# Output stores of one expert without waits between them, the overflow loop ahead of the last wait, and a second GpSimd drain

## The chip, the core and the metric

The kernel runs on one core of a Trainium2 chip. The metric is the device time of one launch in microseconds (us). Three runs of the kernel before gave 753.13, 756.99 and 752.94 us; their median is 753.13 us.

## What is computed

Attention with a window and a few sink tokens, then a two-layer MLP with squared ReLU, then a mixture of 8 experts with top-2 routing. The part that the change touches is the last one. Cut from the reference:

```python
N, D, E, F = (1536, 512, 8, 1024)
logits = x @ w_gate
noise_scale = np.log1p(np.exp(x @ w_noise))
noisy_logits = logits + noise_scale * noise
top2 = np.argpartition(-noisy_logits, 2, axis=1)[:, :2]
...                                   # softmax over the two: top2_w
out = np.zeros((N, D), dtype=np.float32)
for e in range(E):
    for k in range(2):
        mask = top2[:, k] == e
        h = np.maximum(x[mask] @ w1[e], 0.0)
        out[mask] += top2_w[mask, k, None] * (h @ w2[e])
```

So every token's output row is a sum of two experts' rows.

## The kernel before

**Stages.** Attention runs in 24 batches, the MLP in three groups of 512 tokens, and each group's router work is mixed into the next group. The router scatters each token's row (`x_rows`, with its weights and its token number in extra columns) into a table in device memory, `expert_rows`, with one region for each expert. Then the 8 experts follow, one after the other; the code calls an expert's work "unit u". A unit has 416 rows (`UNIT`) in `UT` = 4 tiles t. Units 1 to 6 are "wide": their rows are cut into four tiles of 104 rows, and their second layer is computed transposed. Units 0 and 7 use tiles of 128 rows at offsets 0, 64, 192 and 288 (`ROWS_OFF`), so that tile 1 overlaps tile 0 by 64 rows and tile 3 overlaps tile 2 by 32; in an overlap the weight of the later tile is set to zero by the mask `own`, and the row adds zeros to a token that the earlier tile also writes. If an expert has more than 416 rows, an overflow loop of up to `OVER` = 7 iterations follows on each engine, and each iteration does its work only if `j < over`.

**One result tile.** TensorE (PE) fills a bank of PSUM (`layer2_tile`, or `layer2_chunk` and `output_T` in a wide unit). ScalarE (ACT) scales it by the routing weight into `y_sb` (`result_out` L739, `rows_result` L755) and adds one to the semaphore `e_y`. `y_sb` has two buffers, taken by t % 2, so ACT first waits until the store before the last has landed (L738, L754). GpSimd (POOL) then issues `store`, L556, an indirect DMA that adds the tile's rows to `out` at the token numbers in `meta_tok`. Each store adds 16 to `y_stored` when it has landed.

**Order on POOL.** POOL issues the 24 scatters (L544), then 32 stores, in program order. In the loop at L561 it waits for `e_y` and `e_meta`, issues the store, and then waits for that store to land (L567) before it goes on. Behind the last store's wait it reads the number of overflow iterations from `tables` (L569), runs the loop (L570, L571) and leaves the block. The block's end (L97) has a drain on each engine and then a barrier over all engines, with which the program ends.

**Order on the other engines.** VectorE (DVE) makes the low halves of the split weights (`split_lo`, L1094) and inputs (`input_lo`, L1132) for unit u + 1 while PE is in layer 2 of unit u, and between them runs `unit_meta` twice (L1140, L1142), which fills `meta_w` and `meta_tok`; before it, it waits until all stores of the units before u have landed (L1214). PE starts a unit when the low half of all four input tiles is there (`e_xT_lo`, L1545). SyncE (SP) issues the plain loads and stores in one row: after attention the second half of the MLP's weights, then 13 zero stores that clear `out` (L391), then empty rows into `expert_rows`, and then it waits for the MLP to come to its last group (L400).

## Time and profile before

| | |
|---|---|
| median of three runs | 753.13 us |
| profiled execution's own span | 749.1 us |
| instructions in the trace | 12401 |
| PE busy | 707.0 us (94%) |
| DVE busy | 308.5 us (41%) |
| ACT busy | 286.7 us (38%) |
| POOL busy | 115.6 us (15%) |
| PE's share of the chain that ended last | 89% |
| 32 output stores on POOL, L556 | 51.6 us busy, mean 1614 ns |

The span runs from the first to the last instruction of the profiled execution, and the run time contains some microseconds more on either side of it. A store's busy time is the time in which POOL makes its descriptors; the data land later. PE is busy nearly all the time, so two kinds of places matter: those where PE stands still, and what comes after PE's last matmul. The drain and the branches belong to POOL's sequencer ("POOLq"), which is not counted as busy.

### The profile page before, as it was taken

Reading aid. Unit: us, or ns where it says so; the run is one execution under the profiler, and the core shown is the slowest. Engines: PE = TensorE matmul, PEld = TensorE weight load, DVE = VectorE, ACT = ScalarE, POOL = GpSimd, SP = SyncE. Lnnn points to the kernel's source line nnn. Section 1 sums busy time; section 2 is a strip of 40 time slices with the busy share of each in tenths; the row PEclk is TensorE's granted clock in tenths of the full one; section 3 lists DMA queues with packets and bytes.
Section 4 is the critical chain, followed back from the end, with each engine's and each line's share of the span. In section 5 each row is a group of like instructions: output and inputs, shape, how many; then the busy total and the mean of one; then the engine's idle time right before and its main releaser. Section 6 shows DMA issues by size and latency. Waiting matters only on the chain.

```text
span 749.1 us, 12401 instructions
## 1 busy us (share of the span) xinstructions
PE 707.0 (94%) x4940; PEld 626.2 (84%) x4940; DVE 308.5 (41%) x728; ACT 286.7 (38%) x557; POOL 115.6 (15%) x124
## 2 busy tenths in 40 slices
PE   4998979999999999999998799999999999999991
PEld 3887858888788887888878699999999999999981
DVE  3887743622312533125654146532535342516200
ACT  3776742512222323223432144435344443435310
POOL 4077000000000040000501302002020102021221
PEclk9999999999999999999997899999999999999996
DMA  8698439800000020005334517273645546361232
GB/s 240 223 295 286 140 103 391 290 1 0 1 1 0 2 116 0 0 0 196 143 118 169 168 18 205 95 262 56 217 91 172 144 114 204 109 208 24 27 49 29
DMA packets 39378, 91.88 MB, mean 123 GB/s; under 512 B 6680, under 2 KB 6680, under 8 KB 39320
## 3 DMA queue, kind: packets, MB, share of 16 engines
q1 hardware_dynamic: 32504, 77.42, 30.1%
q0 software_dynamic: 6528, 13.66, 9.1%
q8 instruction: 39, 0.64, 0.4%
q14 instruction: 19, 0.16, 0.1%
q10 hardware_dynamic: 288, 0.00, 0.0%
HBM read 67.03 MB, written 24.03 MB: 122 GB/s over the span
## 4 chain that ended last, share of the span: by engine, by line
PE 89%; DMA 2%; ACT 2%; issue 2%; DVE 2%; POOL 1%; ACTq 0%; SPq 0%; DVEq 0%; POOLq 0%
PE ps L1453 20%; PE ps L1374 18%; PE ps L1313 17%; PE ps L1484 15%; PE ps L1468 5%; PE ps L1253 3%; PE ps L1285 3%; PE ps L1441 2%; PE ps L1266 2%; PE ps L1496 1%; ACT s_probs L602 1%; PE ps L1267 1%; DMA lens_raw<-window 1%; PE ps L1391 1%; PE ps L1297 1%
## 5 line engine op out<-in xcount | busy, mean ns | idle before, releaser
L556 POOL DMA_INDIRECT out<-y_sb,meta_tok x32 | 51.6, 1614 | 268.1 <-ACT y_sb L755 188.9
L1148 DVE SCALAR_TENSOR_TENSOR hT_lo<-ps,hT_hi 128x416 fp32r<-128x416 f32 (+2 forms) x64 | 37.1, 590 | 135.5 <-ACT hT_hi L728 135.4
L1094 DVE TENSOR_TENSOR w_lo<-w_raw,w_hi 128x2048 fp32r<-128x2048 f32 x36 | 82.5, 2291 | 21.3 <-ACT w_hi L688 21.1
L865 DVE SCALAR_TENSOR_TENSOR g_sb<-ps,g_sb 128x512 f32<-128x512 f32 x48 | 33.2, 692 | 121.0 <-ACT g_sb L622 119.8
L622 ACT ACTIVATE g_sb<-ps 128x512 f32<-128x512 f32 x48 | 28.7, 598 | 141.5 <-PE ps L1313 141.5
L1374 PE MATMUL ps<-w_hi,gT_hi 128*128 128x512 f32 x192 | 77.6, 404 | 4.3 <-DVE gT_lo L871 4.3
L1374 PE MATMUL ps<-w_lo,gT_hi 128*128 128x512 f32 x192 | 76.8, 400 | 0.0
L1374 PE MATMUL ps<-w_hi,gT_lo 128*128 128x512 f32 x192 | 76.6, 399 | 0.0
L544 POOL DMA_INDIRECT expert_rows<-x_rows,slots_i x24 | 26.9, 1120 | 314.2 <-DVE slots_i L1084 307.8
L1484 PE MATMUL ps<-hT_hi,w_hi 128*128 128x416 f32 x192 | 69.6, 363 | 0.0
L688 ACT ACTIVATE w_hi<-w_raw 128x2048 fp32r<-128x2048 f32 x36 | 69.0, 1917 | 0.0
L1453 PE MATMUL ps<-xgT_hi,w_hi 128*128 128x416 f32 (+2 forms) x288 | 65.3, 350 | 3.5 <-DVE hT_lo L1148 3.5
L1484 PE MATMUL ps<-hT_lo,w_hi 128*128 128x416 f32 x192 | 67.5, 352 | 0.0
L1484 PE MATMUL ps<-hT_hi,w_lo 128*128 128x416 f32 x192 | 67.4, 351 | 0.0
L728 ACT ACTIVATE hT_hi<-ps 128x416 fp32r<-128x416 f32 (+2 forms) x64 | 32.5, 517 | 87.4 <-PE ps L1453 87.4
L1453 PE MATMUL ps<-xgT_lo,w_hi 128*128 128x416 f32 (+2 forms) x288 | 62.6, 340 | 0.0
L1453 PE MATMUL ps<-xgT_hi,w_lo 128*128 128x416 f32 (+2 forms) x288 | 62.3, 339 | 0.0
L1453 PEld LDWEIGHTS ps<-xgT_hi,w_hi 128*128 128x128 f32 x288 | 50.4, 196 | 4.3 <-DVE hT_lo L1148 3.6
L1313 PE MATMUL ps<-xT_hi,w_hi 128*128 (+1 forms) x192 | 53.5, 400 | 0.0
L1453 PEld LDWEIGHTS ps<-xgT_lo,w_hi 128*128 128x128 f32 x288 | 51.9, 195 | 0.4
L602 ACT ACTIVATE s_probs<-s_probs,s_min 128x208 f32<-128x208 f32 x96 | 43.8, 456 | 21.3 <-DVE s_min L855 21.3
L1453 PEld LDWEIGHTS ps<-xgT_hi,w_lo 128*128 128x128 f32 x288 | 51.6, 194 | 0.4
(173 smaller groups left out, 1230.5 us busy)
## 6 DMA issues: line engine op xcount, KB each, us to landing
w_raw<-w SPq DMA_DIRECT2D x32, 1024.0 KB, 9.7
v_sb<-v SPq DMA_DIRECT2D x8, 832.0 KB, 4.8
expert_rows<-pad_rows SPq DMA_DIRECT2D x24, 262.0 KB, 5.6
xg<-expert_rows SPq DMA_DIRECT2D x24, 212.9 KB
w_raw<-w_in SPq DMA_DIRECT2D x4, 1024.0 KB, 9.0
w_raw<-w_out SPq DMA_DIRECT2D x4, 1024.0 KB, 10.4
vt_sb<-v_tail SPq DMA_DIRECT2D x8, 480.0 KB, 7.4
k_sb<-kT SPq DMA_DIRECT2D x8, 456.0 KB, 10.1
```

The costliest lines, as they stand in the source:

```text
L556: pool.indirect_dma_start(out=out, out_offset=bass.IndirectOffsetOnAxis(ap=meta_tok[0:rows, s, t:t + 1], axis=0), in_=y_sb[0:rows, n % 2, ...
L602: act.activation(a, a, ACT.Exp, bias=s_min[:, buf, u:u + 1], scale=-1.0, accum_out=s_sum[:, buf, u:u + 1]).then_inc(s_exp, 1)
L688: act.activation(piece(w_hi, s, i), piece(w_raw, s, i), ACT.Copy).then_inc(w_hi_done, 1)
L728: act.activation(hT_hi[:, fs[0]:fs[-1] + 1, cols], ps[:, H_BANKS[i % 3], 0:len(fs) * n].rearrange("p (f s) -> p f s", s=n), ACT.Relu).then ...
L865: dve.scalar_tensor_tensor(g_sb[:, b, :], ps[:, 4 + b, :], 0.0, g_sb[:, b, :], ALU.max, ALU.mult).then_inc(m_sq, 1)
L1094: dve.tensor_tensor(piece(w_lo, s, i), piece(w_raw, s, i), piece(w_hi, s, i).bitcast(F32), ALU.subtract).then_inc(ready, 1)
L1148: dve.scalar_tensor_tensor(hT_lo[:, fs[0]:fs[-1] + 1, cols], ps[:, H_BANKS[i % 3], 0:len(fs) * n].rearrange("p (f s) -> p f s", s=n), 0.0, ...
L1313: m = pe.matmul(ps[:, 4 + b, :], w[:, s, l1_cols(c, fl * P, P)], x[:, c, bass.ds(g * GROUP, GROUP)], start=(i == 0 and c == 0), stop=(i == ...
L1374: m = pe.matmul(ps[:, tt, :], a[:, b, tt * P:(tt + 1) * P], w[:, s, l2_cols(fl)], start=(f == 0 and i == 0), stop=(f == FC1 - 1 and i == 2))
L1453: m = pe.matmul(ps[:, H_BANKS[i % 3], at * n:(at + 1) * n], w[:, slot, l1_cols(c, f * P, P)], x[:, c, cols], start=(k == 0 and c == 0), st ...
L1468: m = pe.matmul(ps[:, Y_BANKS[t % 2], :], a[:, f, rows_of(t)], w[:, slot, l2_cols(f)], start=(f == 0 and k == 0), stop=(f == HALF_F - 1 an ...
L1484: m = pe.matmul(ps[:, Y_BANKS[c % 2], 0:UNIT], w[:, slot, at:at + P], a[:, f, :], start=(f == 0 and k == 0), stop=(f == HALF_F - 1 and k = ...
```

## The change

- `y_stored` becomes two semaphores, for even and odd tiles. POOL no longer waits after each store; it waits once ahead of each unit for all stores of the units before (`all_stored`). ACT's wait for its buffer of `y_sb` stays, now on the semaphore of its parity. The wait of DVE ahead of `unit_meta` stays, on both semaphores.
- Stores of one unit can now be in flight together, so they must not name the same row of `out`. Rows without weight (overlaps and empty rows) are sent to spare rows of `out` behind the tokens, 128 for each tile. `out` grows from 1664 to 2048 rows (16 zero stores in place of 13), POOL makes the table `spare` with one more iota, and `unit_meta` has five instructions in place of two.
- POOL reads the number of overflow iterations ahead of the last unit, and the overflow loop runs ahead of the wait for the last unit's stores.
- Ahead of the last unit's stores, behind the wait for all earlier ones, POOL executes one more `drain`.

```diff
+UT_ROWS = 4 * P
...
-CAP = N_TOK + P
+CAP = N_TOK + UT_ROWS
...
+        def stored_before(u, t):
+            return 16 * (UT // 2) * u + 16 * (t // 2)
...
+            pool.iota(spare[:, :], [[P, UT]], base=N_TOK, channel_multiplier=1, allow_small_or_imprecise_dtypes=True)
...
-                                        bounds_check=CAP - 1).then_inc(y_stored, 16)
+                                        bounds_check=CAP - 1).then_inc(y_stored[t % 2], 16)
+            def all_stored(u):
+                for slot in y_stored:
+                    pool.wait_ge(slot, stored_before(u, 0))
+            def read_overflow():
+                pool.wait_ge(tables_ready, 1)
+                return pool.value_load(tables[0:1, T_ALL:T_ALL + 1], min_val=0, max_val=OVER)
             for u in range(N_EXP):
+                if u == N_EXP - 1:
+                    over = read_overflow()
+                if u > 0:
+                    all_stored(u)
+                if u == N_EXP - 1:
+                    pool.drain()
                 for t in range(UT):
                     n = UT * u + t
                     pool.wait_ge(e_y, n + 1)
                     pool.wait_ge(e_meta, 4 * u + 2 * (t // 2) + 2)
                     store(u, n, u % 2, t)
-                    pool.wait_ge(y_stored, 16 * (n + 1))
-            pool.wait_ge(tables_ready, 1)
-            over = pool.value_load(tables[0:1, T_ALL:T_ALL + 1], min_val=0, max_val=OVER)
             with pool.Fori(0, OVER) as j:
                 with pool.If(j < over):
...
+            all_stored(N_EXP)
...
-                    act.wait_ge(y_stored, 16 * (n - 1))
+                    act.wait_ge(y_stored[t % 2], stored_before(u, t))
...
-                dve.tensor_copy(meta_tok[r, s, ts].unsqueeze(2), xg[r, ts, COL_TOK:COL_TOK + 1]).then_inc(e_meta, 1)
+                tok = xg[r, ts, COL_TOK:COL_TOK + 1].rearrange("p t a -> p (t a)")
+                dve.scalar_tensor_tensor(meta_own[r, s, ts], tok, float(N_TOK), mine, ALU.is_lt, ALU.mult).then_inc(e_own, 1)
+                dve.tensor_tensor(meta_off[r, s, ts], tok, spare[r, ts], ALU.subtract).then_inc(e_own, 1)
+                dve.wait_ge(e_own, n + 2)
+                dve.tensor_tensor(meta_off[r, s, ts], meta_off[r, s, ts], meta_own[r, s, ts], ALU.mult).then_inc(e_own, 1)
+                dve.wait_ge(e_own, n + 3)
+                dve.tensor_tensor(meta_tok[r, s, ts], meta_off[r, s, ts], spare[r, ts], ALU.add).then_inc(e_meta, 1)
...
-                            dve.wait_ge(y_stored, 16 * UT * u)
+                            for slot in y_stored:
+                                dve.wait_ge(slot, stored_before(u, 0))
```

POOL's program from the first output store to the first iteration of the overflow loop, before (L556 is the store, L569 the read of the number of iterations, L570 and L571 the loop; waits that stand ahead of an instruction are printed with it):

```order
L556 DMA out<-y_sb,meta_tok 1664x512 [waits e_meta,e_y,out_zeroed]
L556 DMA out<-y_sb,meta_tok 1664x512 [waits e_meta,e_y,y_stored] x31
L569 TENSOR_LOAD tables [waits tables_ready,y_stored]
L569 ISA x2
L570 UNCONDITIONAL_BRANCH
L571 COMPARE_AND_BRANCH
```

The same in the change from the sixth unit on, with the end of the block as its last row (L567 is the store, L579 the read, L594 and L595 the loop; a drain is not printed in this view, it stands ahead of the last unit's first store):

```order
L567 DMA out<-y_sb,meta_tok 2048x512 [waits e_y,e_meta,y_stored1,y_stored0]
L567 DMA out<-y_sb,meta_tok 2048x512 [waits e_meta,e_y] x3
L579 TENSOR_LOAD tables [waits tables_ready]
L579 ISA x2
L567 DMA out<-y_sb,meta_tok 2048x512 [waits y_stored1,y_stored0,e_meta,e_y]
...
L594 UNCONDITIONAL_BRANCH
L595 COMPARE_AND_BRANCH
...
L98 UNCONDITIONAL_BRANCH [waits y_stored1,y_stored0]
```

The read moved ahead of the last four stores, and the last wait for `y_stored` moved from ahead of the loop to behind it.

DVE's program around the first `unit_meta` of a wide unit, before (L1132 and L1094 prepare the next unit's inputs and weights):

```order
L1094 TENSOR_TENSOR w_lo<-w_raw,w_hi 128x2048 [waits w_piece0,w_hi_done]
L1132 TENSOR_TENSOR xgT_lo<-ps,xgT_hi 128x4x104 [waits e_xT_hi]
L1140 TENSOR_TENSOR meta_w<-xg,ones 104x2 [waits xg_in,y_stored]
L1142 CAST meta_tok<-xg 104x2
L1094 TENSOR_TENSOR w_lo<-w_raw,w_hi 128x2048 [waits w_piece1,w_hi_done]
```

The same in the change:

```order
L1123 TENSOR_TENSOR w_lo<-w_raw,w_hi 128x2048 [waits w_piece0,w_hi_done]
L1161 TENSOR_TENSOR xgT_lo<-ps,xgT_hi 128x4x104 [waits e_xT_hi]
L1169 TENSOR_TENSOR meta_w<-xg,ones 104x2 [waits xg_in,y_stored1,y_stored0]
L1173 SCALAR_TENSOR_TENSOR meta_own<-xg,ones 104x2
L1174 TENSOR_TENSOR meta_off<-xg,spare 104x2
L1176 TENSOR_TENSOR meta_off<-meta_off,meta_own 104x2 [waits e_own]
L1178 TENSOR_TENSOR meta_tok<-meta_off,spare 104x2 [waits e_own]
L1123 TENSOR_TENSOR w_lo<-w_raw,w_hi 128x2048 [waits w_piece1,w_hi_done]
```

The cast has become four small instructions, of which two wait for the ones ahead of them.

## Rows read from the trace of the kernel before

**Rows 1.** Busy time by stretch: start:end, length, busy us of each engine (instructions)
```profile
455.00:711.00 256.00, 256.00 (x1440) 251.36 (x1439) 104.14 (x143) 108.32 (x152) 38.23 (x24) 1.00 0.49 141
734.00:749.00 15.00, 0.00 (x0) 0.00 (x0) 0.00 (x0) 0.05 (x1) 1.55 (x1) 0.61 0.17 24
```

**Rows 2.** Chain that ended last, its last long pieces: start us, us, what
```profile
730.66 4.39 DMA out<-y_sb,meta_tok
...
735.82 1.55 POOL out L556
```

**Rows 3.** Timeline of POOL, last expert's four stores: start us, busy us [idle before <-releaser]
```profile
719.63 1.58 POOL L556 DMA_INDIRECT out<-y_sb,meta_tok  x1 [3.89 <-DMA out<-y_sb,meta_tok]
725.18 1.57 POOL L556 DMA_INDIRECT out<-y_sb,meta_tok  x1 [3.96 <-DMA out<-y_sb,meta_tok]
730.66 1.57 POOL L556 DMA_INDIRECT out<-y_sb,meta_tok  x1 [3.91 <-DMA out<-y_sb,meta_tok]
735.82 1.55 POOL L556 DMA_INDIRECT out<-y_sb,meta_tok  x1 [3.59 <-DMA out<-y_sb,meta_tok]
```

**Rows 4.** Timeline of ACT, last tile of unit 6, first and last of unit 7
```profile
707.93 0.69 ACT L755 ACTIVATE y_sb<-ps,meta_w 104x512 f32<-104x512 f32 x1 [1.34 <-DMA out<-y_sb,meta_tok]
...
716.64 0.69 ACT L739 ACTIVATE y_sb<-ps,meta_w 128x512 f32<-128x512 f32 x1 [5.05 <-PE ps L1468]
...
733.37 0.69 ACT L739 ACTIVATE y_sb<-ps,meta_w 128x512 f32<-128x512 f32 x1 [4.89 <-PE ps L1468]
```

**Rows 5.** Timelines of ACT and POOL, a store of unit 0 that waited for ACT
```profile
431.39 0.69 ACT L739 ACTIVATE y_sb<-ps,meta_w 128x512 f32<-128x512 f32 x1 [5.94 <-PE ps L1468]
...
432.93 1.58 POOL L556 DMA_INDIRECT out<-y_sb,meta_tok  x1 [10.72 <-ACT y_sb L739]
```

**Rows 6.** Instructions by line (sequencers): xcount: ns min/median/max, first to last start
```profile
L569 POOLq TENSOR_LOAD <-tables x1: 322/322/322, 740.5 to 740.5; - x1
...
L570 POOLq MOVE  x8: 29/29/38, 741.1 to 743.8; - x8
L570 POOLq ALU_OP  x7: 32/32/53, 741.4 to 744.1; - x7
...
L97 ACTq DRAIN  x1: 8/8/8, 737.3 to 737.3; - x1
L97 POOLq DRAIN  x1: 4642/4642/4642, 744.2 to 744.2; - x1
...
L1580 POOLq DRAIN  x1: 199/199/199, 0.4 to 0.4; - x1
```

**Rows 7.** Output stores (L556), all 32: from issue to landing
```profile
DMA to landing us min/median/max: 4.4/4.7/9.1
```

**Rows 8.** Waits for output stores, ACT's and DVE's: us in total, times, longest
```profile
ACT y_sb L755 <- DMA out<-y_sb,meta_tok: 35.3, 11, 4.6
...
DVE meta_w L1140 <- DMA out<-y_sb,meta_tok: 22.9, 5, 4.9
```

**Rows 9.** Timeline of DVE, router and units 0 and 1
```profile
394.86 0.18 DVE L1008 TENSOR_SCALAR r_t<-r_u 128x32 f32<-128x32 f32 x1 [2.35 <-ACT r_u L674]
...
405.20 0.76 DVE L1075 TENSOR_TENSOR run_count<-run_count,ps 128x8 f32<-128x8 f32 x4 [2.70 <-PE ps L1400]
...
434.64 0.62 DVE L1148 SCALAR_TENSOR_TENSOR hT_lo<-ps,hT_hi 128x448 fp32r<-128x448 f32 x1 [8.46 <-ACT hT_hi L728]
...
451.14 2.29 DVE L1094 TENSOR_TENSOR w_lo<-w_raw,w_hi 128x2048 fp32r<-128x2048 f32 x1 [0.62 <-ACT w_hi L688]
453.35 0.58 DVE L1132 TENSOR_TENSOR xgT_lo<-ps,xgT_hi 128x416 fp32r<-128x416 f32 x1
```

**Rows 10.** Chain that ended last, PE's start of unit 1
```profile
454.70 18.19 PE ps L1453 x96
```

**Rows 11.** Waits of SP and POOL that cover the added work: us in total, times, longest
```profile
SPq L400 <- PE ps L1374: 201.2, 1, 201.2
...
POOL w_hi L529 <- DMA w_raw<-w_in: 31.0, 2, 27.1
```

More of the change, by code:

```diff
@@ L130, in build @@
         own = mem.place("own", [P, UT], F32)
+        spare = mem.place("spare", [P, UT], F32)
         meta_w = mem.place("meta_w", [P, 2, UT], F32)
@@ L200, in build @@
         y_sb = exp.place("y_sb", [P, 2, DM], F32)
+        meta_own = exp.place("meta_own", [P, 2, UT], F32)
+        meta_off = exp.place("meta_off", [P, 2, UT], F32)
         sums = Memory(nc, mlp.at, mlp.end)
@@ L247, in build @@
         e_l1, e_h_hi, e_h_lo = sem("e_l1"), sem("e_h_hi"), sem("e_h_lo")
-        e_l2, e_y, y_stored = sem("e_l2"), sem("e_y"), sem("y_stored")
+        e_l2, e_y = sem("e_l2"), sem("e_y")
+        y_stored, e_own = [sem("y_stored0"), sem("y_stored1")], sem("e_own")
         e_yT, e_yrows = sem("e_yT"), sem("e_yrows")
@@ L566, in _ @@
                     store(u, n, u % 2, t)
-                    pool.wait_ge(y_stored, 16 * (n + 1))
-            pool.wait_ge(tables_ready, 1)
-            over = pool.value_load(tables[0:1, T_ALL:T_ALL + 1], min_val=0, max_val=OVER)
             with pool.Fori(0, OVER) as j:
                 with pool.If(j < over):
+                    u = j + N_EXP
+                    for slot in y_stored:
+                        pool.wait_ge(slot, stored_before(u, 0))
+                        carry(pool)
                     for t in range(UT):
@@ L574, in _ @@
                         carry(pool)
-                        store(j + N_EXP, t, 0, t)
-                        pool.wait_ge(y_stored, 16 * UT * j + 16 * (UT * N_EXP + t + 1))
+                        store(u, t, 0, t)
+                    for slot in y_stored:
+                        pool.wait_ge(slot, stored_before(u + 1, 0))
                         carry(pool)
+            all_stored(N_EXP)
         @block.scalar
@@ L749, in rows_result @@
             def rows_result(u, s, t):
-                n = UT * u + t
                 act.wait_ge(e_yrows, yT_count(u) + t + 1)
                 act.wait_ge(e_meta, 4 * u + 2 * (t // 2) + 2)
-                act.wait_ge(y_stored, 16 * (n - 1))
+                act.wait_ge(y_stored[t % 2], stored_before(u, t))
                 act.activation(y_sb[0:PART, t % 2, :], ps[0:PART, X_BANKS[t % 2], :], ACT.Copy,
@@ L1141, in unit_meta @@
                                   ALU.mult).then_inc(e_meta, 1)
-                dve.tensor_copy(meta_tok[r, s, ts].unsqueeze(2), xg[r, ts, COL_TOK:COL_TOK + 1]).then_inc(e_meta, 1)
+                n = 6 * u + 3 * half
+                tok = xg[r, ts, COL_TOK:COL_TOK + 1].rearrange("p t a -> p (t a)")
[5 more added lines that the diff above has]
+                dve.tensor_tensor(meta_tok[r, s, ts], meta_off[r, s, ts], spare[r, ts], ALU.add).then_inc(e_meta, 1)
             def hidden_lo(u, use):
@@ L1212, in _ @@
                         if t % 2:
-                            dve.wait_ge(y_stored, 16 * UT * u)
+                            for slot in y_stored:
+                                dve.wait_ge(slot, stored_before(u, 0))
                             unit_meta(u + 1, (u + 1) % 2, u + 1, t // 2, 64 * (u + 2))
@@ L1226, in _ @@
                         input_lo(u, t)
-                    dve.wait_ge(y_stored, 16 * UT * j + 16 * UT * N_EXP)
-                    carry(dve)
+                    for slot in y_stored:
+                        dve.wait_ge(slot, stored_before(u, 0))
+                        carry(dve)
                     for half in range(2):
```

## The prediction

> **What bounds the kernel now.** I read the busy time by stretch first, then the chain of work that ended last, then the last expert on POOL, ACT and the sequencers. From 455 to 711 us PE is busy in every one of 256 us [rows 1]. Nothing that makes DVE, ACT or POOL faster in that stretch can shorten it, however long they wait there for stores (ACT 35.3 us, DVE 22.9 us in total [rows 8]); PE does not wait for them. From 734 us on, PE does nothing [rows 1], and 15 us are left. The chain ends there: the landing of the third store of unit 7, and the fourth store behind it [rows 2]. The rows of the sequencers show what follows [rows 6]: the read of the overflow count at 740.5, the moment at which the last store has landed; the loop's first instruction at 741.1 and its last at 744.1; then POOL's drain at 744.2, which takes 4.64 us. ACT's drain started at 737.3 [rows 6], so the other engines are not what the end waits for. The rest, 749.1 - 744.2 - 4.64 = 0.26 us, is the barrier. So the 15 us are, in order: last store late and landing, read and loop, drain. The change touches all of them.
>
> The profiled execution's span is 749.1 us and the median is 753.13; I keep the 4.0 us between them as it is.
>
> **Stores without waits.** In unit 7 ACT makes a tile about every 5.6 us (716.64 to 733.37 for three steps [rows 4]), and the stores run every 5.2 to 5.6 us [rows 3], each starting when the one before has landed. Their rate is PE's anyway; what the waits cost is a backlog that came from unit 6. A store that waits only for ACT starts 432.93 - (431.39 + 0.69) = 0.85 us after ACT's end [rows 5]. The last tile is ready at 733.37 + 0.69 = 734.06 [rows 4], so its store can start at 734.91 in place of 735.82 [rows 3]: 0.91 us gained. ACT's wait for its buffer does not come back in unit 7, since a store lands after 4.7 us [rows 7] and its buffer is wanted again after two tiles, 11 us. From its start to the read behind its landing the last store took 740.5 - 735.82 = 4.68 us. In the change the third store starts about 5.6 us ahead of it and has landed, so the last one is as alone as before: landed at 734.91 + 4.68 = 739.59.
>
> **Read and loop.** The read has moved ahead of unit 7, where POOL waits for stores in any case. The loop takes 744.2 - 741.1 = 3.1 us [rows 6] and now lies between the last store's issue and the wait for its landing. If POOL's sequencer goes on only after the store's 1.55 us [rows 3], it starts at 736.46 and is done at 739.56, just inside the landing at 739.59; if it goes on at once, 1.5 us earlier. So the drain starts at about 739.6 in place of 744.2. That is 4.6 us, of which 0.9 are the backlog and 3.7 the read and the loop. If this cover were gone, the 3.1 us would come back.
>
> **The drain.** This is the uncertain term. The trace has two drains on POOL: 0.199 us at the program's start, ahead of any indirect DMA, and 4.642 us at the end, behind 24 scatters and 32 stores, 3.7 us after the last of them had landed [rows 6]. It cannot be a wait for data. Nor is it a long tail of the last store: in unit 7 POOL starts a store every 5.2 to 5.6 us [rows 3], while the drain ends 744.2 + 4.64 - 735.82 = 13.0 us after the start of the last one. So it is work that these DMAs have left, done at the drain. If it grows with their number, 4.64 / 56 = 0.08 us for each, the early drain takes over 52 of the 56, and four are left: 0.33 us for the last drain. From below it is bounded by 0.2 us, the drain with nothing behind it; from above by 4.64 us. I take 0.33, near the lower row, since all that tells the two rows apart is the DMAs that lie between a drain and the one ahead of it. Gain 4.3 us, bounds 0 and 4.4.
>
> The early drain costs nothing, by this cover. It starts when unit 6's last store has landed. That tile's ACT waited 1.34 us for a store, at 707.93 [rows 4]; without the wait the store starts at 706.59 + 0.69 + 0.85 = 708.1 and has landed at 712.8. Unit 7's first store is due at 716.64 + 0.69 + 0.85 = 718.2 [rows 4]: 5.4 us for a drain of at most 4.64. If it ended later, the first two stores would follow late, 1.9 us apart, and only when the second lands after 733.37 does ACT's last tile wait for its buffer: 733.37 - 4.7 - 1.9 = 726.8, a drain of 14 us.
>
> **DVE.** 16 calls of `unit_meta` have three more instructions each, two of them held by the one ahead. Held small instructions follow at about 0.2 us (four in 0.76 us [rows 9]), so a call grows by 0.2 to 0.6 us; I take 0.5. Expert 0's two calls are followed by idle times of 2.35 and 8.46 us [rows 9]. The tightest place is the start of unit 1: behind the first call for it DVE idles 0.62 us ahead of a weight split at 451.14, the last low half ends at 453.35 + 0.58 = 453.93 [rows 9], and PE needs it at 454.70 [rows 10]. 0.62 + 0.77 = 1.39 us of slack hold 0.6. In the later units up to 4.9 us of waiting for stores [rows 8] go away in the same place, since these now land earlier. On the path: 0. `meta_tok` also releases SP's loads of the rows for the unit after, which so come up to 0.6 us later; PE wants these only in the second layer of the next unit, behind a first layer of 18 us [rows 10].
>
> **Zero stores and iota.** Three more zero stores stand in SP's row ahead of a wait of 201.2 us [rows 11], and one small iota on POOL ahead of a wait of up to 27.1 us for weights [rows 11]. 0.
>
> **Sum.** 739.6 + 0.33 + 0.26 = 740.2 us of span, and 4.0 outside it: 744.2 us, 1.2% less than 753.13.
>
> **Rivals.**
>
> The last drain stays as long: a drain behind indirect DMAs has a fixed price, however many they are. For it speaks that the trace has only one such drain, so that a number of DMAs and the mere presence of one cannot be told apart; against it, that the start's drain behind other POOL work is short. Time: 739.6 + 4.64 + 0.26 + 4.0 = 748.5 us. The Trainium skill (GPSIMD Engine Reference, section 2.1, Instruction dispatch) has a rule of this kind: the first call of freshly loaded code on GpSimd pays about 6 us that no instruction in the profile shows. By it, if the stores made POOL load the drain's code anew, the last drain would cost about 6 us and the time would be some 750 us, an estimate from that page; no run here shows a load, and the trace's 4.64 us is shorter [rows 6].
>
> The drain shrinks by part, a fixed share beside a share for each DMA: halfway, 2.5 us, time 746.4 us.
>
> The drain is a wait that ends at a set time after the last landing. It ended 744.2 + 4.64 - 740.5 = 8.3 us behind it; then hiding the loop only lengthens the drain, and the backlog's 0.9 us is all that stays: 752.2 us, no change. For it: the early drain and the last one each have four stores close ahead. Against it: a wait for nothing that the transfers still do.
>
> Slower: the early drain itself is long, and POOL stands in it when unit 7's stores are due. It loses from 14 us on, one for one. To end slower than before by over 0.5%, 3.8 us, it must eat the 8.9 us of gain too, so it must take more than 14 + 8.9 + 3.8 = 27 us, for which no row speaks (longest 4.64 [rows 6]).
>
> That the change does not do what it says: the stores stay in a row because two buffers of `y_sb` and PE's rate pace them. For unit 7 this is so, and is in the sum already (0.91 us, not four waits).
>
> **How the numbers follow.** Chances: shrunk drain (744.2) 0.58; part (746.4) 0.12; fixed drain (748.5) 0.16; set time (752.2) 0.08; slower 0.06, from the long drain and what I have not seen. The range runs from a drain of 0.2 us and a little less of landing, 743.6, to the fixed drain, 748.9, and holds 0.86. About 0.5%, 3.8 us, is what a measurement here can tell from no change; 749.4 is that bound. The fixed drain lies 0.9 us below it, and I count three quarters of it as faster: 0.58 + 0.12 + 0.12 = 0.82 faster, 0.12 same, 0.06 slower.
>
> **What would show it.** In the new profile: unit 7's last store about 0.85 us after ACT's end; the loop's instructions ahead of the last store's landing; two long-or-short drains in POOL's sequencer, the early one of some 4.3 us ahead of the first store of unit 7 and the last one under 0.5 us. An early and a last drain of 4.6 us each would be the fixed price; a last drain that ends 8.3 us behind the landing, the set time. PE must stay busy without a gap from unit 1 on; a gap at unit 1's start would show DVE's price to be over 1.39 us. The forecast is wrong if the last drain stays over 2 us.

## The result, and the profile after

The changed kernel takes 740.28 us (median of four runs, 739.54 to 740.57), the kernel before 753.04 us beside it. The ratio is 0.9833, with a 95% interval of 0.9804 to 0.9863. So it is faster by 1.7%, some 12.6 us. The prediction was 744.2 us with a range of 743.6 to 748.9: the sign is right, the size is not, and the time lies 3.3 us below the range. The profiled execution ran 740.18 us with a span of 738.4.

**The end.** POOL's timeline for unit 7's four stores in the kernel after (start us, busy us, then in brackets the idle time ahead and what ended it; to be read against [rows 3]):

```profile
716.57 1.58 POOL L567 DMA_INDIRECT out<-y_sb,meta_tok  x1 [8.70 <-issue]
721.81 1.56 POOL L567 DMA_INDIRECT out<-y_sb,meta_tok  x1 [3.65 <-ACT y_sb L769]
727.36 1.56 POOL L567 DMA_INDIRECT out<-y_sb,meta_tok  x1 [3.98 <-ACT y_sb L769]
732.94 1.55 POOL L567 DMA_INDIRECT out<-y_sb,meta_tok  x1 [4.01 <-ACT y_sb L769]
```

And ACT's last tile there:

```profile
731.47 0.69 ACT L769 ACTIVATE y_sb<-ps,meta_w 128x512 f32<-128x512 f32 x1 [4.89 <-PE ps L1506]
```

Before, every one of these stores waited for a DMA; now the last three wait for ACT, and the last one starts 732.94 - (731.47 + 0.69) = 0.78 us after ACT's end. It was 1.76 us before [rows 3, 4].

Instructions of the sequencers in the kernel after, by line (xcount: ns min/median/max, first to last start us), against [rows 6]. L579 is the read, L594 the loop, L588 the early drain, L98 the end of the block:

```profile
L579 POOLq TENSOR_LOAD <-tables x1: 741/741/741, 706.0 to 706.0; - x1
...
L588 POOLq DRAIN  x1: 4315/4315/4315, 711.4 to 711.4; - x1
...
L594 POOLq MOVE  x8: 29/29/38, 732.7 to 735.5; - x8
L594 POOLq ALU_OP  x7: 32/32/53, 733.0 to 735.7; - x7
...
L98 POOLq DRAIN  x1: 369/369/369, 737.8 to 737.8; - x1
```

The loop runs from 732.7 to 735.7 while the last store is under way. It begins even ahead of the store's own start at 732.94, so POOL's sequencer does not wait for the 1.55 us of the store, a point that the prediction had left open. The last drain starts at 737.8, when that store has landed (4.9 us after its start), and takes 0.369 us in place of 4.642. The early drain takes 4.315 us and is over at 715.7; the first store of unit 7 starts at 716.57.

**The rest.** Waits for output stores in the kernel after (us in total, times, longest), against [rows 8]: ACT's have more than halved, and DVE has none left.

```profile
ACT y_sb L784 <- DMA out<-y_sb,meta_tok: 15.9, 9, 3.3
```

And TensorE's own pace. One row from the busy time by stretch for each kernel (start:end, length, busy us and instructions of PE, PEld, DVE, ACT and POOL, granted clock, DMA share, GB/s), from the third `g_sb` of the MLP on ACT to the 48th and last, the same work with the same 1185 matmul records in both. Before:

```profile
118.89:381.62 262.73, 262.36 (x1185) 213.35 (x1184) 97.12 (x182) 81.86 (x120) 19.18 (x16) 1.00 0.19 72
```

After:

```profile
119.81:379.80 259.99, 259.53 (x1185) 212.92 (x1184) 96.82 (x182) 81.79 (x120) 20.09 (x16) 1.00 0.21 77
```

The same matmuls end 2.74 us sooner, at a granted clock of 1.00 (the level of 2.4 GHz) in both, though the change does not touch the MLP. The experts are quicker too. From the first `hT_hi` of unit 1 to that of unit 7 on ACT's timeline, before:

```profile
457.01 0.52 ACT L728 ACTIVATE hT_hi<-ps 128x416 fp32r<-128x416 f32 x1 [1.59 <-PE ps L1453]
...
693.39 0.52 ACT L728 ACTIVATE hT_hi<-ps 128x416 fp32r<-128x416 f32 x1 [1.76 <-PE ps L1453]
```

After:

```profile
456.31 0.52 ACT L758 ACTIVATE hT_hi<-ps 128x416 fp32r<-128x416 f32 x1 [1.53 <-PE ps L1491]
...
691.58 0.52 ACT L758 ACTIVATE hT_hi<-ps 128x416 fp32r<-128x416 f32 x1 [1.77 <-PE ps L1491]
```

That is 236.38 us and 235.27 us: 1.11 us less. Together 3.85 us that no step of the prediction has. What the change does to TensorE's operands in these stages is to take 64 bytes of each SBUF partition for `spare` (16 bytes, rounded up to 64), ahead of `g_sb`, `gT_hi`, `gT_lo`, `x_rows` and `xgT_lo`, so that these tiles lie 64 bytes further. The small router tables and `yT` behind them move too. `w_hi`, `w_lo`, `xT_hi` and `xT_lo` stay.

ACT's last tile comes only 1.9 us sooner in the second profile (731.47 against 733.37). The other 2 us went into two stretches that differ between executions of any kernel: up to the third `g_sb` (118.89 and 119.81 us), and from the MLP's end to unit 1 (75.39 and 76.51 us). The kernel before, run once more, took 119.34 and 76.37 us there.

### The profile page after: what moved, and what is told of

Read it like the earlier page. It is cut to its first block, busy times and chain, and to the rows that moved or that the text cites. A ratio compares the mean times of both kernels' runs of the same rounds, so it can differ in the third digit from the quotient of the medians.

```text
span 738.4 us, 12462 instructions
## 1 busy us (share of the span) xinstructions
PE 704.0 (95%) x4940; PEld 625.5 (85%) x4940; DVE 315.0 (43%) x776; ACT 287.3 (39%) x557; POOL 116.9 (16%) x125
## 4 chain that ended last, share of the span: by engine, by line
PE 89%; ACT 4%; DVE 2%; issue 2%; DMA 2%; POOL 1%; ACTq 0%; SPq 0%; DVEq 0%; POOLq 0%
PE ps L1491 20%; PE ps L1412 17%; PE ps L1351 17%; PE ps L1522 15%; PE ps L1506 5%; PE ps L1291 3%; PE ps L1323 3%; ACT s_probs L632 2%; PE ps L1479 2%; PE ps L1304 1%; PE ps L1534 1%; PE ps L1305 1%; PE ps L1429 1%; DMA lens_raw<-window 1%; PE ps L1423 1%
## 5 line engine op out<-in xcount | busy, mean ns | idle before, releaser
L567 POOL DMA_INDIRECT out<-y_sb,meta_tok x32 | 52.1, 1627 | 265.4 <-ACT y_sb L784 169.8
L1412 PE MATMUL ps<-w_hi,gT_lo 128*128 128x512 f32 x192 | 75.1, 391 | 0.0
```

Source lines behind the costliest of these rows:

```text
L567: pool.indirect_dma_start(out=out, out_offset=bass.IndirectOffsetOnAxis(ap=meta_tok[0:rows, s, t:t + 1], axis=0), in_=y_sb[0:rows, n % 2, ...
L1412: m = pe.matmul(ps[:, tt, :], a[:, b, tt * P:(tt + 1) * P], w[:, s, l2_cols(fl)], start=(f == 0 and i == 0), stop=(f == FC1 - 1 and i == 2))
```

## The experiments

Two questions: is each term of the predicted sum (drain 4.3, loop and read 3.7, backlog 0.9 us) what it was said to be, and where do the further 3.9 us come from? Times are medians; a ratio is to the kernel before on the same chip, with its 95% interval. One per mille of the time is 0.75 us. "More than the change" means the difference of two such ratios on 753 us; it is uncertain by about 3 us either way, so the sizes of the terms are read from the traces.

### The parts one at a time

**No early drain.** The change without its extra drain:

```diff
-                if u == N_EXP - 1:
-                    pool.drain()
```

> The change without its early drain, all else as in the change. Theory (the drain's work grows with the number of indirect DMAs since the drain ahead of it; the change's two drains took 4.32 us for 52 of them and 0.37 us for 4): the last drain covers all 56 and takes 4.6 us again, the span grows by 4.3 us and the time too, to about 744.5 us. Rival (a drain is short because the read and the loop are no longer between the landing and the drain, or because the stores go out in another rhythm): the last drain stays under 1 us and the time at 740.3 us. Second question, the 2.1 us by which the time outside the span shrank (4.0 before, 1.8 in the change): if the early drain does that, it is back near 4 us here and the time is 746.6; if not, it stays at 1.8.

Measured: 744.63 us, ratio 0.9888 [0.9853, 0.9923], that is 4.1 us more than the change. Its last drain, as a sequencer row:

```profile
L98 POOLq DRAIN  x1: 4642/4642/4642, 739.2 to 739.2; - x1
```

4642 ns again, to the nanosecond the drain of before [rows 6]. The early drain is what shortens the last one, and the drain's price does not depend on whether the last four stores wait for each other.

**The loop behind the last wait.** The change with a wait for all stores ahead of the overflow loop:

```diff
+            all_stored(N_EXP)
             with pool.Fori(0, OVER) as j:
```

> The change, but the wait for the last unit's stores stands ahead of the overflow loop again (the read of its count stays early). Theory: the loop's 3.1 us stand between landing and last drain again: 743.4 us, last drain 0.37 us as in the change. Rival (the last drain is a wait to a set time behind the last landing): the drain shortens by as much as the loop takes, no change in time: 740.3 us.

Measured: 743.70 us, ratio 0.9881 [0.9849, 0.9912]: 3.6 us more than the change. The last drain is as short as in the change, so it does not end at a set time behind the landing:

```profile
L98 POOLq DRAIN  x1: 369/369/369, 741.3 to 741.3; - x1
```

It starts 8.2 us after the last store (733.12), in the change 4.9. The loop's cover is worth about its length, 3.3 us in the traces.

**Stores in a row.** The change with a wait behind each store, as in the kernel before:

```diff
                     store(u, n, u % 2, t)
+                    if n < UT * N_EXP - 1:
+                        pool.wait_ge(y_stored[t % 2], stored_before(u, t) + 16)
```

> The change, but each store again waits for the one ahead to land, the last one's landing excepted, so that the overflow loop still runs under it. Theory (the serial stores only left a backlog): the last store starts about 0.8 us after a landing and some 0.9 us later than in the change; the time is 741.2 us, ACT and DVE wait for stores as before, PE does not. Rival (PE's last matmul came 1.9 us earlier because stores land earlier): PE ends 1.9 us later here and the time is 743 us.

Measured: 747.44 us, ratio 0.9932 [0.9913, 0.9951], 7.5 us more than the change. I had expected about one. POOL's timeline shows why, from the last store of unit 6 on (the early drain in it is 4315 ns at 719.0, as in every kernel that has it there):

```profile
713.74 1.60 POOL L567 DMA_INDIRECT out<-y_sb,meta_tok  x1 [4.09 <-DMA out<-y_sb,meta_tok]
724.23 1.58 POOL L567 DMA_INDIRECT out<-y_sb,meta_tok  x1 [8.89 <-issue]
730.02 1.56 POOL L567 DMA_INDIRECT out<-y_sb,meta_tok  x1 [4.20 <-ACT y_sb L771]
735.66 1.56 POOL L567 DMA_INDIRECT out<-y_sb,meta_tok  x1 [4.08 <-DMA out<-y_sb,meta_tok]
741.03 1.55 POOL L567 DMA_INDIRECT out<-y_sb,meta_tok  x1 [3.81 <-DMA out<-y_sb,meta_tok]
```

Unit 6's last store starts 5.7 us behind its ACT tile, which ended at 708.02. So the early drain begins late, and unit 7's first store starts 7.9 us behind its own tile (ACT's end at 716.32); in the change that is 1.15 us (716.57 against 714.73 + 0.69). A chain of stores that each wait for the one before runs every 5.4 to 5.8 us. PE makes a tile every 5.58 us (unit 7's tiles on ACT in the change: 714.73, 720.31, 725.89, 731.47), so the chain never catches up, and the lag reaches the end: the last store starts 5.4 us behind its tile. It even holds ACT's tiles, whose buffers come free late. Without that hold the last tile would have been ready at 715.63 + 3 x 5.58 + 0.69 = 733.06; counted from there the last store is 8.0 us late, against 0.78 in the change. ACT's waits for output stores in this kernel, unit 7's tiles (us in total, times, longest):

```profile
ACT y_sb L771 <- DMA out<-y_sb,meta_tok: 12.4, 2, 7.4
```

**The early drain alone.** The kernel before with a drain ahead of unit 7 and nothing else:

```diff
             for u in range(N_EXP):
+                if u == N_EXP - 1:
+                    pool.drain()
```

> The kernel before with one more GpSimd drain ahead of the last unit and nothing else. Theory (work by number): the early drain takes 4.3 us behind unit 6's last landing (which is at about 718.8 us, so the drain ends at about 723 and the first store of unit 7 comes some 3 to 4 us late; the stores then catch up by PE's pace or not quite, up to 1 us late at the end), the last drain 0.37 us: 753.0 - 4.3 = 748.8 us, up to 749.8 with the backlog. Rival (a fixed price for a drain behind indirect DMAs): last drain 4.6 us, no change, 753 us or up to 754. If the early drain alone shrinks the time outside the span by 2.1 us, 746.7.

Measured: 753.11 us, ratio 1.0006 [0.9984, 1.0027]: nothing gained. The drains, as sequencer rows, have the lengths of those in the change:

```profile
L563 POOLq DRAIN  x1: 4315/4315/4315, 722.8 to 722.8; - x1
...
L97 POOLq DRAIN  x1: 369/369/369, 753.5 to 753.5; - x1
```

What the last drain loses, the early one puts in front of a chain without slack: the first store of unit 7 starts at 728.03 and the last one at 745.02, 5.65 us behind an ACT tile that ended at 739.37. This is the same lag as in the run above. (The profiled execution took 755.91 us, more than the median.) So an early drain pays only if the stores behind it can close up.

**The free stores alone.** The change without the early drain, and with read and loop behind the last wait:

```diff
-                if u == N_EXP - 1:
-                    over = read_overflow()
...
-                if u == N_EXP - 1:
-                    pool.drain()
...
+            all_stored(N_EXP)
+            over = read_overflow()
```

> The stores without waits alone (two semaphores, spare rows, longer metadata), without the early drain, and with the read and the loop behind the last wait as in the kernel before. Prediction's term (a backlog of 0.9 us in unit 7): 752.1 us. Theory now (the backlog is larger in most executions, since the stores of before come slower than PE's tiles): about 753.0 - 2.5 = 750.5 us, or 749 if PE's end is earlier too. Last drain 4.64 us.

Measured: 747.44 us, ratio 0.9939 [0.9916, 0.9962], a gain of 4.6 us where the backlog explains 0.9, and a lower time than any that I had expected. It has `spare` in the same place as the change; with the 3.6 us that the place turns out to be worth (below), 1.0 is left for the stores.

**The kernel before once more**, to see whether 0.9 us is the usual backlog or was small in one execution.

> The kernel before itself, another execution with its trace. The time outside the span was taken as 4.0 us from a span and a median of different executions; in the runs with both it is 1.8 us. Theory (the profiled execution of before was simply a quick one, by about 2 us, because its eight stores of units 6 and 7, each waiting for the one ahead, came every 5.45 us where other kernels with serial stores show 5.6 to 5.7): here the time outside the span is 1.8 us again, the stores come every 5.6 us or more, and the last one starts over 1.5 us behind PE's due time in place of 0.9. Rival (the difference lies in PE): the last store comes about 0.9 us late and PE's last matmul ends some 2 us later, near 735.4 us. The time is 753 us either way.

Measured: 752.46 us, ratio 1.0003, and in its profile the last store starts at 737.41 behind an ACT tile that ended at 734.83 + 0.69 = 735.52: 1.9 us, of which 0.8 remain with free stores. The backlog is 1.1 us here and 0.9 in the first profile. So the missing time is not in the stores; PE's end must have moved.

### What a drain costs

**The early drain moved ahead of all output stores**, so that 24 scatters lie before it and 32 stores behind it:

```diff
+            pool.drain()
             for u in range(N_EXP):
...
-                if u == N_EXP - 1:
-                    pool.drain()
```

> The change with its early drain moved from the last unit to the place between the 24 scatters and the first output store. Theory (0.082 us for each indirect DMA of either kind since the last drain, and 0.04 us): early drain 24 x 0.082 + 0.04 = 2.0 us, last drain 32 x 0.082 + 0.04 = 2.7 us, time 742.6 us. Rival (the scatters cost less than the accumulating stores, or the work goes by rows): last drain up to 4.6 us, early drain shorter than 2 us. The scatters are still landing when this drain starts: if a drain waits for landing, it takes over 2.9 us.

Measured: 740.47 us (one run, no interval), against 742.6 expected; in this execution ACT's last tile came at 729.39, 2.1 us ahead of the change's, and the drains have the lengths that the time was worked out from. The drains as sequencer rows:

```profile
L582 POOLq DRAIN  x1: 12857/12857/12857, 405.1 to 405.1; - x1
...
L98 POOLq DRAIN  x1: 2671/2671/2671, 735.8 to 735.8; - x1
```

The last drain gives the law, for drains that start when everything has landed. Behind 56 indirect DMAs it takes 4642 ns, behind 52 it takes 4315, behind 32 it takes 2671, and behind 4 it takes 369. All four lie on 0.0822 us for each DMA since the drain before, plus 0.04: 56 x 0.0822 + 0.04 = 4.64; 32 x 0.0822 + 0.04 = 2.67. Scatters and accumulating stores cost the same. By rows (104 in a store of units 1 to 6, else 128) the price would be 0.64 ns a row behind 4 stores and 0.75 ns behind 32, so the number of DMAs fits better. The 0.04 us is not the same everywhere: the drain at the program's start, with no DMA behind it, takes 0.199 [rows 6].

The early drain of this run starts at 405.1, when the last eight scatters have not yet run on POOL, and it outlasts their landing. The last of them, from the chain that ended last (start us, us, what):

```profile
414.20 2.75 DMA expert_rows<-x_rows,slots_i
```

It lands at 416.95, and the drain ends at 418.0. By the law the drain's own work is 24 x 0.0822 + 0.04 = 2.01 of its 12.86 us, but only 1.0 us lies behind the landing. So about half of the work was done before.

**More drains**: two in a row ahead of unit 7, and one between the overflow loop and the last wait:

```diff
                 if u == N_EXP - 1:
                     pool.drain()
+                    pool.drain()
...
+            pool.drain()
             all_stored(N_EXP)
```

> The change with two early drains in a row in place of one, and a third drain between the overflow loop and the wait for the last stores, while the last of them is in flight. Theory (work by number, no wait for landing): second early drain about 0.04 to 0.2 us; the third takes about 0.37 us under the last store's flight; the last drain then takes 0.04 to 0.2 us; the time is 0.2 to 0.3 us lower than the change's, too little to measure. Rival (a drain waits until the data have landed): the third drain takes as long as the last store flies, about 2 us, and the last drain is short all the same. Rival (work only for landed stores): the third drain is short and the last one 0.1 to 0.37 us, no gain.

Measured: 740.65 us, ratio 0.9839 [0.9804, 0.9874], no different from the change. The drains as sequencer rows:

```profile
L588 POOLq DRAIN  x1: 4315/4315/4315, 712.0 to 712.0; - x1
L589 POOLq DRAIN  x1: 40/40/40, 716.4 to 716.4; - x1
...
L608 POOLq DRAIN  x1: 2118/2118/2118, 736.9 to 736.9; - x1
...
L98 POOLq DRAIN  x1: 40/40/40, 739.3 to 739.3; - x1
```

A drain right behind another costs 0.04 us, so the price is neither fixed nor a set time. The third one starts at 736.9, while the last store, started at 734.01, is under way; by the trace that store lands at 738.85. Its own work of 0.37 us would have ended at 737.3, but it ends at 739.05, so it waits for what is in flight. Yet it ends only 0.2 us behind the landing: part of its work was done before, as in the long one of the run above. How a drain divides its work while transfers are under way stays open. From the last landing to the end of the last drain it is 0.5 us here and 0.6 in the change, a gain too small for the times to show.

### Where TensorE's 3.9 us come from

**The kernel before with 64 unused bytes** where the change puts `spare`:

```diff
+        mem.place("unused", [P, UT], F32)
```

> The kernel before with an unused table of 64 bytes in each partition at the place in SBUF where the change puts its table of spare rows; nothing else. In the traces PE's steady MLP step takes 5.55 us in the three executions with the old layout and 5.47 us in every kernel with the new table, one expert 39.66 and 39.53 us; over the program this is some 3 us, the part of the gain that the steps of the forecast do not hold. Theory (the table moves everything behind it, g_sb, gT_hi, gT_lo, x_rows and the experts' low inputs, by 64 bytes, and PE's reads then meet fewer others): step 5.47 us, time about 749.5 us. Rival (the stores, the DVE's metadata or the program's instructions do it): step 5.55 us, no change, 752.5 us.

Measured: 749.21 us, ratio 0.9967 [0.9948, 0.9986], faster by 2.5 us with nothing changed in any instruction. The MLP stretch of above, from its busy time by stretch:

```profile
120.76:380.70 259.94, 259.48 (x1185) 212.93 (x1184) 96.80 (x182) 81.79 (x121) 20.11 (x16) 1.00 0.19 72
```

259.94 us, as in the change. The experts, from the first `hT_hi` of unit 1 to that of unit 7, take 235.28 us, against 235.27 in the change:

```profile
455.96:691.24 235.28, 235.28 (x1330) 231.28 (x1329) 98.28 (x131) 101.74 (x141) 33.43 (x21) 1.00 0.51 150
```

**The change with `spare` elsewhere**, behind the tiles that it had moved, so that every tile that was in the kernel before has its old place:

```diff
-        spare = mem.place("spare", [P, UT], F32)
...
+        spare = mlp.place("spare", [P, UT], F32)
```

> The change with its table of spare rows at another place in SBUF, behind the router's tables, so that g_sb, gT_hi, gT_lo, x_rows and the experts' low inputs stand at the addresses that they have in the kernel before. Theory (layout): the MLP step is 5.55 us again, the time 740.3 + 3 = 743.4 us, which is what the forecast's own steps give from a start of 752.5 to 753. Rival (the stores or the metadata make PE quicker): step 5.47 us, 740.3 us.

Measured: 742.45 us, ratio 0.9881 [0.9855, 0.9906]. The same stretch:

```profile
119.17:381.96 262.79, 262.43 (x1185) 213.37 (x1184) 97.11 (x182) 81.80 (x121) 19.17 (x16) 1.00 0.21 77
```

262.79 us, as before. The experts, although their stores do not wait here, take 236.38 us again:

```profile
456.74:693.12 236.38, 236.38 (x1330) 232.13 (x1329) 105.65 (x169) 102.66 (x141) 33.03 (x21) 1.00 0.50 150
```

Against the change it loses 3.6 us (the difference of the ratios), which fits the 3.85 us read from the two profiles. On the 753.13 us that the prediction went by, 0.9881 is 744.2 us: this is the kernel that the prediction describes.

**Only `gT_hi` and what follows moved.** The kernel before with the 64 bytes between `g_sb` and `gT_hi`:

```diff
+        mlp.place("unused", [P, UT], F32)
```

> The kernel before, with 64 unused bytes per partition placed between g_sb and gT_hi: g_sb stays where it was, gT_hi, gT_lo, x_rows and xgT_lo lie 64 bytes further; nothing else differs. If the place of what TensorE reads (gT_hi, gT_lo, xgT_lo) makes it quicker in the change, the stretch of an expert falls from 39.66 us to 39.53 and that of a steady step (from one g_sb to the next on ScalarE) from 5.55 us to 5.47, as in the kernel before with everything from g_sb on moved. If it is the place of g_sb, which ScalarE and VectorE write and read, the stretches stay at 39.66 and 5.55. The time: about 749.5 us in the first case and 752.5 in the second, which one look does not tell well apart; the stretches do.

Measured: 749.67 us (one run; the kernel before, beside it, 753.29). The same stretch:

```profile
118.23:378.29 260.06, 259.60 (x1185) 213.03 (x1184) 96.82 (x182) 81.83 (x120) 20.09 (x16) 1.00 0.20 75
```

260.06 us: `g_sb` is cleared, and `gT_hi` and what lies behind it are left: `gT_hi` and `gT_lo` in the MLP, `xgT_lo` (at the place of `gT_hi`) in the experts, and the tiles after them, which no run moved alone.

That TensorE reads the moved tiles faster is not all of it. Two of the MLP's forms of matmul in the same stretch, one with `gT_lo` and one that reads only `xT_hi` and `w_hi`, which stayed (busy us, mean ns). The kernel before:

```profile
L1374 PE MATMUL ps<-w_hi,gT_lo 128*128 128x512 f32 x180 | 71.0, 394 | 0.0
...
L1313 PE MATMUL ps<-xT_hi,w_hi 128*128 128x512 f32 x52 | 14.1, 394 | 0.0
```

This run:

```profile
L1375 PE MATMUL ps<-w_hi,gT_lo 128*128 128x512 f32 x180 | 70.0, 389 | 0.0
...
L1314 PE MATMUL ps<-xT_hi,w_hi 128*128 128x512 f32 x52 | 13.9, 389 | 0.0
```

Both forms fall from 394 to 389 ns. A record's end is modelled, but from start to start, too, the matmuls that read `xT_hi` and `xT_lo` fall, from 231.4 to 229.6 ns in the mean. Whatever makes TensorE slower at the old place also reaches matmuls whose own operands did not move.

This run holds something else. Its unit 5 took 40.71 us in place of 39.53. The wait of PE in the view of waits (us in total, times, longest):

```profile
PE ps L1485 <- DVE hT_lo L1149: 0.9, 1, 0.9
```

ACT's timeline there:

```profile
631.49 0.69 ACT L756 ACTIVATE y_sb<-ps,meta_w 104x512 f32<-104x512 f32 x1 [6.14 <-DMA out<-y_sb,meta_tok]
632.07 0.91 ACT L729 ACTIVATE hT_hi<-ps 128x416 fp32r<-128x416 f32 x2
```

ACT stood 6.14 us at a tile whose buffer was still being stored, the `hT_hi` queued behind it came late, DVE's `hT_lo` after it, and PE stood still for 0.90 us. From issue to landing, this run's stores took:

```profile
DMA to landing us min/median/max: 4.5/4.7/8.8
```

Two long landings came in a row, by the trace. The store ahead started at 615.36 and landed 8.8 us later, at 624.14; the store that ACT waited for could not start before that, started at 624.98 and landed 6.4 us later, at 631.38. With serial stores the waits in mid-expert are thus close to PE; the longest in the profile of before was 4.6 us [rows 8]. In the change it is 3.3.

**A further 64 bytes** in the change, to see whether the effect is just old place against any other:

```diff
         spare = mem.place("spare", [P, UT], F32)
+        mem.place("unused", [P, 16], F32)
```

> The change with another 64 bytes unused behind its table of spare rows, so that g_sb and all behind it are moved by 128 bytes in all. Theory (it is the place modulo 128 bytes that counts): step 5.55 us again, 743.4 us. Rival (any other place, or a longer period): 5.47 us or another value; if it is lower, the time falls under 740 us and this beats both kernels.

Measured: 738.22 us, ratio 0.9817 [0.9791, 0.9844]. The same stretch:

```profile
117.61:376.94 259.33, 258.81 (x1185) 212.91 (x1184) 96.60 (x182) 81.86 (x120) 19.99 (x16) 1.00 0.21 78
```

I had expected the old pace to return at 128 bytes. It did not: 259.33 us is a little quicker still. This is the fastest kernel of the study, 13.8 us under the one before by its ratio; that it beats the change itself by 1.2 us is not shown, since the intervals overlap, but the stretch is 0.66 us shorter.

## Where the prediction failed, and what it had right

**The bound.** Right in its main point: PE sets the time up to its last matmul, and what follows it is worth attacking. From the start of ACT's last tile to the end of the span it was 749.1 - 733.37 = 15.7 us and is 738.4 - 731.47 = 6.9 us, a gain of 8.8 us where the prediction's terms add up to 8.9. Wrong in saying that DVE, ACT and POOL cannot matter however long they wait for stores: a wait of 6.14 us on ACT cost PE 0.90 us in one run. And the stretch did become shorter, since PE's own instructions became quicker, which the argument from the other engines' waits does not see.

**The step that failed: "Zero stores and iota" at 0.** The prediction costed `spare` by the one instruction that fills it. Its 64 bytes were not costed at all. They move tiles that PE reads and others behind them, and PE gains 2.74 us in the MLP and 1.11 us in the experts. With the bytes elsewhere, the change gives 744.2 us; with the bytes alone, the kernel before gains 2.5 us. The sum misses 740.28 by 3.9 us, which is the size of this term. That its kernel without the place came out at 744.2 to the tenth is luck, with intervals of some 2 us. By the ratios of the runs the terms are 1.0 us (stores), 4.1 (drain), 3.6 (loop) and 3.6 (place), 12.3 in all, where the change gains 12.6; each of the four is uncertain by about 3 us, and the traces give 1.0, 4.3, 3.8 (with the read) and 3.9. No rival had the place, and so the lower end of the range, set by a drain of 0.2 us, was too high.

**Stores without waits: 0.91 us.** The last store gained 1.76 - 0.78 = 0.98 us on ACT. Right as a size in the sum, but incomplete as an explanation. It is the price of the waits in the kernel before. Once the early drain is there, the same waits cost 7.5 us, since a lag does not heal when the chain runs at PE's pace. The prediction's "the first two stores would follow late, 1.9 us apart" could hold for free stores only; no run here had free stores behind a drain long enough to test it. So the parts do not add: the drain alone gives nothing, the stores alone 1, both together 5.4, with the early read (some 0.5 us) in it (the run with the loop behind the last wait, 9.0 us, less 3.6 for the place).

**Read and loop: 3.7 us.** Right. Three microseconds of loop now lie inside the landing; with the loop put back 3.6 us return by the ratios and 3.3 in the trace. The read gives the rest: with both behind the last wait the drain starts at 739.8, 8.6 us after the last store at 731.16, 0.5 us more than with the loop alone. The read itself takes 741 ns in its new place in place of 322, but at 706.0, ahead of a wait that lasts until 711.4.

**The drain: 0.33 and 4.3 us.** Right, and the choice between the bounds fell on the true law: 0.369 us behind four DMAs, 4.315 behind 52. The fixed price (748.5), the part (746.4) and the set time after the landing (752.2) are refuted by the 0.04 us of a drain behind a drain and by four points on one line. The early drain was covered nearly, not wholly. It began at 711.4, 5.1 us after the start of unit 6's last store, where I had reckoned 4.7, and unit 7's first store was due at 714.73 + 0.69 + 0.95 = 716.37 (0.95 us is what it takes behind ACT in the run without early drain): 5.0 us of cover in place of 5.4. The drain ended at 715.7, and POOL needed another 0.87 us from there to the store, which I had not counted. So that store was 0.2 us late, which its end in "issue" in place of ACT also shows; the second one followed ACT again, and the end lost nothing.

The Trainium skill (GPSIMD Engine Reference, section 2.1, Instruction dispatch) would let the first call of freshly loaded code on GpSimd cost about 6 us outside any instruction. No drain here shows such a gap: the last one starts 4.9 us after the last store, whose landing fills nearly all of it, and takes 0.369 us.

**DVE: 0.5 us each, hidden.** Right. The call ahead of unit 1 in the kernel after, from its first instruction to the weight split behind it:

```profile
446.95 0.15 DVE L1169 TENSOR_TENSOR meta_w<-xg,ones 104x2 f32<-104x2 f32 x1
...
447.56 2.29 DVE L1123 TENSOR_TENSOR w_lo<-w_raw,w_hi 128x2048 fp32r<-128x2048 f32 x1
...
452.71 0.58 DVE L1161 TENSOR_TENSOR xgT_lo<-ps,xgT_hi 128x416 fp32r<-128x416 f32 x1
```

The chain that ended last has PE's start of unit 1:

```profile
454.06 17.62 PE ps L1491 x96
```

0.61 us for a call, in place of 0.14 before (447.60 to 447.74), and the last low half still ends 454.06 - 453.29 = 0.77 us ahead of PE, the same as before [rows 9, 10]. The 0.62 us of idle time ahead of a weight split took up the growth.

**The 4.0 us outside the span.** Wrong in its reading, harmless in its effect. Every execution with both numbers has 1.8 us outside its span (740.18 against 738.4; the kernel before, run again, 752.40 against 750.6). The other 2.2 us lay between one execution and the median of others: the profile of before was one of the quick ones. So the miss of 3.9 us shows as 1.8 us in the span (740.2 against 738.4) and 2.2 us outside it; counted from a kernel before of usual length, all of it lies in the span.

## What to carry to other kernels

A new tile in SBUF is a change to the place of every tile after it: write down what moves, and where a gain shows in a stage that the edit does not touch, give the bytes another place before explaining it by the edit. A wait behind each transfer looks free while the chain just keeps up with its producer; ask what one late start does to it, since a chain without slack carries a lag to the end. Two edits that each give nothing or little can be worth much together, so test them both alone and in pairs.

## What the runs showed of the hardware

- A drain on GpSimd that starts when all data have landed costs 0.0822 us for each indirect DMA issued since the last drain, plus 0.04 us (measured with 0, 4, 32, 52 and 56). With 56 behind it that is 4.64 us at the end of the kernel, and most of it can be paid earlier. One that starts while DMAs are in flight lasts until they have landed, and 0.2 and 1.0 us longer in the two runs that have one.
- The place of tiles in a partition changes TensorE's pace at the full granted clock (1.00): 262.8 us for 1185 matmul records at the old place, 260.0 with `gT_hi` and all behind it moved by 64 bytes, 259.3 with 128. Matmuls that read only tiles that stayed become quicker as well (394 to 389 ns). Which rule lies behind it is open; I only moved tiles, and tried two steps. The Trainium skill (SBUF — State Buffer, section SBUF: two separate sides) says of the ports of TensorE and ScalarE that they "never wait on anyone", and names no place in a partition that is slower than another. No run here tells whether the slower matmuls wait for another engine, for TensorE's own weight loads, or for neither.
- One landing of an output store can be twice the median (4.6 to 10.0 us, median 5.2, from issue to landing in the kernel after), and with serial stores two long ones in a row (8.8 and 6.4 us) reached PE once, for 0.90 us.
